# Last chunk of the first MLP: both token halves in one unit, product by product in turns on two PSUM banks

## The edit

`mlp3` now takes both halves of a unit at once. For each weight block and each of the three products, it issues the matmul of half 0 and then that of half 1, into the two banks of the halves, so that two matmuls in a row have the same weights. H0 stays as it was, half after half. The waits go with it: an H unit waits until both halves of the H unit two before it are multiplied, a B unit until both halves of the B unit two before it are added, and each block k of a B unit until half 1 of its H result is split. Both halves' results are signalled behind the last two matmuls. The number of matmuls, the order on the other engines and the buffers are the same.

```diff
-            def mlp3(i, half):
+            def mlp3(i):
                 u = MLP[i]
-                c = slice(half * CHL, (half + 1) * CHL)
+                cols = [slice(half * CHL, (half + 1) * CHL) for half in range(2)]
+                unit = NM * NC + i
                 if u[0] == "H":
-                    n = h3_index(u[1], half)
-                    if n >= H3 + 4:
-                        pe.wait_ge(gu_done, n - 3)
-                    hidden(NM * NC + i, bank[H3_BANKS[n % 4]][:, 0:CHL], x3_hi[:, :, c], x3_lo[:, :, c],
-                           KC * NC + KC * half if u[1] == 0 else None)
+                    ns = [h3_index(u[1], half) for half in range(2)]
+                    if u[1] == 0:
+                        for half in range(2):
+                            hidden(unit, bank[H3_BANKS[ns[half] % 4]][:, 0:CHL], x3_hi[:, :, cols[half]],
+                                   x3_lo[:, :, cols[half]], KC * NC + KC * half)
+                        return
+                    if ns[0] >= H3 + 4:
+                        pe.wait_ge(gu_done, ns[1] - 3)
+                    w_ready(unit)
+                    w = wr[:, w_slot(unit)].rearrange("p s (k n) -> p s k n", k=KC)
+                    n = 0
+                    for k in range(KC):
+                        for a, x in ((0, x3_hi), (0, x3_lo), (1, x3_hi)):
+                            for half in range(2):
+                                mm = pe.matmul(bank[H3_BANKS[ns[half] % 4]][:, 0:CHL], w[:, a, k], x[:, k, cols[half]],
+                                               start=(n == 0), stop=(n == 3 * KC - 1))
+                                if n == 3 * KC - 1:
+                                    mm.then_inc(h_done, 1)
+                            n += 1
                     return
                 g, m = u[1:]
-                n = b3_index(g, m, half)
-                if n == B3:
+                ns = [b3_index(g, m, half) for half in range(2)]
+                if ns[0] == B3:
                     bank_free(NM * NC - 2)
                     bank_free(NM * NC - 1)
-                elif n >= B3 + 4:
-                    pe.wait_ge(y_first, firsts(n - 4))
-                    pe.wait_ge(y_added, adds(n - 4))
-                slots = [(h3_index(4 * g + k, half) - H3) % (2 * NG) for k in range(4)]
-                back(NM * NC + i, bank[Y3_BANKS[n % 4]][:, 0:CHL], [g3_hi[:, x] for x in slots], [g3_lo[:, x] for x in slots],
-                     [h3_index(4 * g + k, half) + 1 for k in range(4)])
+                elif ns[0] >= B3 + 4:
+                    pe.wait_ge(y_first, firsts(ns[1] - 4))
+                    pe.wait_ge(y_added, adds(ns[1] - 4))
+                w_ready(unit)
+                w = wr[:, w_slot(unit)].rearrange("p s (k n) -> p s k n", k=4)
+                n = 0
+                for k in range(4):
+                    pe.wait_ge(g_split, h3_index(4 * g + k, 1) + 1)
+                    slots = [(h3_index(4 * g + k, half) - H3) % (2 * NG) for half in range(2)]
+                    for a, gs in ((0, g3_hi), (0, g3_lo), (1, g3_hi)):
+                        for half in range(2):
+                            mm = pe.matmul(bank[Y3_BANKS[ns[half] % 4]][:, 0:CHL], w[:, a, k], gs[:, slots[half]],
+                                           start=(n == 0), stop=(n == 11))
+                            if n == 11:
+                                mm.then_inc(yb_done, 1)
+                        n += 1
...
             for i in range(NM):
-                for half in range(2):
-                    mlp3(i, half)
+                mlp3(i)
                 if i == EARLY - 1:
```

## The computation

```python
def _moe_ref(x, w_in, w_out):            # n_tokens, d_model, d_ff = (2304, 512, 2048)
    h = x @ w_in
    g = h * (1.0 / (1.0 + np.exp(-h)))
    return (g @ w_out).astype(np.float32)

def _moe2_ref(x, w_in, w_out, g_ln):     # d_ff = 1024
    h = x @ w_in
    h_max = np.max(h, axis=-1, keepdims=True)
    e = np.exp(h - h_max)
    sm = e / (np.sum(e, axis=-1, keepdims=True) + 1e-09)
    solu = h * sm
    mu = np.mean(solu, axis=-1, keepdims=True)
    var = np.mean((solu - mu) ** 2, axis=-1, keepdims=True)
    ln = (solu - mu) / np.sqrt(var + 1e-06) * g_ln
    return (ln @ w_out).astype(np.float32)
```

## Baseline

| | before |
|---|---|
| median time, us | 843.25 (842.37 to 846.09) |
| profiled execution, its span, us | 843.3 |
| PE busy | 813.6 us, 96%, x4520 |
| PEld (weight loads) busy | 691.5 us, 82%, x4520 |
| DVE busy | 536.2 us, 64% |
| ACT busy | 401.8 us, 48% |
| POOL busy | 339.1 us, 40% |
| matmuls of H units, all chunks (L1463), share of the chain | 23% |
| matmuls of B units, all chunks (L1475), share of the chain | 22% |

### Its profile

The page is one execution under the profiler, slowest core; times in us unless marked ns, Lnnn a source line. Parts: engine busy times, 40 slices in busy tenths (PEclk is TensorE's granted clock), DMA queues, the critical chain, the costliest instruction groups (busy, mean ns, idle before and its releaser), DMA issues.

```text
span 843.3 us, 13042 instructions
## 1 busy us (share of the span) xinstructions
PE 813.6 (96%) x4520; PEld 691.5 (82%) x4520; DVE 536.2 (64%) x1022; ACT 401.8 (48%) x896; POOL 339.1 (40%) x370
## 2 busy tenths in 40 slices
PE   5878899999999999999999999999999999999997
PEld 4666788888888888888888799999998888888886
DVE  6999686696965766875765341434445666666664
ACT  5979676675755654656645423514202222222222
POOL 6899487767654654655445122403200000000000
PEclk8989999999999999999999999999999999999999
DMA  6622357658566455355353375334200000000000
GB/s 168 179 63 66 109 182 258 227 199 270 179 217 201 129 182 184 112 189 174 125 160 129 128 283 194 129 128 129 88 1 14 26 25 24 13 25 25 25 13 37
DMA packets 67479, 105.62 MB, mean 125 GB/s; under 512 B 29024, under 2 KB 40288, under 8 KB 67168
## 3 DMA queue, kind: packets, MB, share of 16 engines
q1 hardware_dynamic: 67120, 104.85, 38.2%
q10 hardware_dynamic: 304, 0.05, 0.0%
HBM read 83.38 MB, written 21.50 MB: 124 GB/s over the span
## 4 chain that ended last, share of the span: by engine, by line
PE 87%; DVE 7%; ACT 2%; DMA 1%; POOL 1%; SPq 1%; issue 1%; POOLq 0%; ACTq 0%
PE banks L1463 23%; PE banks L1475 22%; PE banks L1533 12%; PE banks L1605 12%; PE banks L1439 5%; PE banks L1412 5%; PE banks L1362 3%; DVE pt_lo L1099 2%; PE banks L1594 2%; PE banks L1368 1%; DVE neg_max L1081 1%; PE banks L1429 1%; DMA q_raw<-in_q_t 1%; DVE k_lo L1043 1%; SPq L552 1%
## 5 line engine op out<-in xcount | busy, mean ns | idle before, releaser
L1475 PE MATMUL banks<-g_hi,wr 128*128 128x512 f32 (+1 forms) x640 | 196.2, 375 | 0.8 <-issue 0.4
L1475 PEld LDWEIGHTS banks<-g_hi,wr 128*128 128x128 f32 x640 | 118.5, 188 | 15.8 <-POOL g_lo L730 0.8
L1463 PE MATMUL banks<-xc_hi,wr 128*128 128x512 f32 x384 | 130.7, 401 | 0.0
L712 POOL TENSOR_SCALAR prob<-prob,inv_sum,gate_all 128x576 f32<-128x576 f32 (+2 forms) x144 | 106.4, 749 | 39.7 <-DVE inv_sum L1092 39.7
L1475 PE MATMUL banks<-g_lo,wr 128*128 128x512 f32 (+1 forms) x320 | 117.6, 367 | 0.0
L730 POOL TENSOR_TENSOR g_lo<-gu,g_hi 128x512 fp32r<-128x512 f32 x48 | 63.7, 1326 | 119.3 <-ACT g_hi L857 119.1
L815 ACT ACTIVATE pt_hi<-banks 128x512 fp32r<-128x512 f32 x144 | 71.6, 519 | 51.8 <-PE banks L1412 50.1
L790 POOL TENSOR_TENSOR st<-st 128x1 f32<-128x1 f32 x18 | 9.9, 549 | 209.1 <-DVE st L1277 209.1
L1099 DVE TENSOR_TENSOR pt_lo<-banks,pt_hi 128x512 fp32r<-128x512 f32 x144 | 81.7, 586 | 8.1 <-ACT pt_hi L815 7.0
L808 ACT ACTIVATE prob<-banks,neg_max 128x576 f32<-128x576 f32 (+2 forms) x144 | 78.2, 549 | 14.7 <-DVE neg_max L1081 11.1
L1463 PEld LDWEIGHTS banks<-xc_hi,wr 128*128 128x128 f32 x384 | 72.7, 189 | 14.3
(11 more groups left out here) (130 smaller groups left out, 1768.7 us busy)
## 6 DMA issues: line engine op xcount, KB each, us to landing
wr<-split_w SPq DMA_DIRECT2D x96, 512.0 KB, 3.4
split_w<-wr SPq DMA_DIRECT2D x32, 512.0 KB, 4.2
k_raw<-in_k_t SPq DMA_DIRECT2D x16, 288.0 KB, 3.2
out<-o SPq DMA_DIRECT2D x18, 256.0 KB, 2.0
q_raw<-in_q_t SPq DMA_DIRECT2D x16, 256.0 KB, 2.8
vm_raw<-in_v_main SPq DMA_DIRECT2D x16, 256.0 KB, 3.4
wr_raw<-in_w_in SPq DMA_DIRECT2D x16, 256.0 KB, 3.9
wr_raw<-in_w_out SPq DMA_DIRECT2D x16, 256.0 KB, 3.7
```

Of the source, the lines that this page charges most:

```text
L712: pool.tensor_scalar(pr, pr, inv_sum[i % 2][:, columns(t, h)], gate, ALU.mult, ALU.mult).then_inc(prob_done, 1)
L1463: mm = pe.matmul(out_bank, w[:, a, k], x[:, k], start=(i == 0), stop=(i == 3 * KC - 1))
L1475: mm = pe.matmul(out_bank, w[:, a, k], g, start=(i == 0), stop=(i == 11))
```

## Measured

Change in run time: +0.80%.

The changed kernel takes 850.93 us (median of 4 runs, 848.99 to 851.19) against 842.86 us for the kernel before (median of 4 runs, 842.37 to 846.09). The ratio of the runs is 1.0080, 95% interval 1.0065 to 1.0095: 6.7 us slower, between 5.5 and 8.0 us. The two medians by themselves lie 8.1 us apart.

A forecast was written before the change was run, and what follows sets the result against it. The prediction took TensorE to bound the last chunk, paced by columns and not weight loads; waits of 1.2 and 4.0 us sum to 5.2 us more, giving 848.4 us, range 845.0 to 850.5.

The forecast's parts named there:

- Equal weights bring nothing: Last chunk, TensorE: columns set the pace at 0.45 ns each, every weight load stays, so no gain is expected.
- The way to the other side: Weight loads set the pace; the second equal one is cheaper: 160 ns, 9.6 us saved, 838.5 us; over 0.5% faster 0.07.
- The wait behind the last hidden-layer unit (H15): Ahead of B(3,0)'s last block: half 1 split about 4.3 us behind H15, matmuls cover 3.1 us; TensorE waits 1.2 us.
- The wait ahead of unit 31: Unit 31 waits whole for unit 29's half 1 add: 1.9 us later plus 2.08 us of matmuls, 4.0 us more.
- The sum, 1.2 + 4.0 = 5.2 us: Last chunk: the waits behind H15 and ahead of unit 31 add up to 5.2 us, giving 848.4 us.
- Nothing is won back: Behind the last chunk's waits TensorE bounds what follows, so the whole 5.2 us stays in the time.

The follow-up runs named there:

- a second profile of the changed kernel: The changed kernel run once more with no edit, beside the kernel before: 852.85 us (5 runs), ratio 1.0098 (1.0084 to 1.0112).

## Review

### Why the prediction was right, and which term it lacked

The forecast was slower, 848.4 us or 5.2 us more, in a range of 845.0 to 850.5 us. Measured were 6.7 us more by the ratio (1.0080, interval 1.0065 to 1.0095), which on the 843.25 us that the forecast started from is 850.0 us. The changed kernel's own median, 850.93 us, lies 0.4 us above the range. The direction and the mechanism were right; the sum lacked a term of 1.57 us or more.

**Main cause.** The changed kernel is slower because TensorE waits 4.40 us ahead of the last of the chunk's 32 units, where it waited 0.41 us, and then runs that unit's 24 matmuls partly at half clock, 5.97 us instead of 4.40. These two are 5.56 of the 6.89 us that the last chunk is longer. TensorE waits for a bank that VectorE frees by one add, and that add stands in VectorE's program behind 8.0 us of work on the second MLP. In the kernel before it stood there too, but, beside TensorE's work, it came 1.9 us earlier, and only the last 12 matmuls waited. With that add moved ahead of this work, and nothing else changed, the last chunk went from 146.19 to 139.96 us (139.30 before the change) and the kernel took 845.93 us, from 1.0080 to 1.0014 of the time before.

**Equal weights bring nothing: right.** The forecast read 0.45 ns a column at 384 and at 512 columns and held the columns, not the weight loads, for what sets the pace. 96 matmuls took 16.64 us in either order. With 320 columns instead of 384 and the same loads, a matmul took 147 ns instead of 173. The way to the other side, 9.6 us won from a cheaper second load, did not show at all. (Its time, 838.5 us, is also 0.3 us off its own sum, 848.4 - 9.6 = 838.8; nothing hangs on that.)

**The wait behind the last hidden-layer unit (H15), forecast 1.2 us: right, and less simple than told.** It measured 1.33 us, 1.03 us idle and 0.30 us to restart. The forecast laid it to the way of H15's half 1 through ScalarE, VectorE and GpSimd, 4.3 us, against 3.1 us of matmuls that the output unit behind it, B(3,0), can do first. The chain shows just that, from 607.82 to 612.13 us. But with B(3,0) alone put back to half after half (851.16 us) the wait stayed, 1.38 us, since half 0 is late too and then has only 1.6 us of matmuls ahead of it. With H15 alone put back (850.96 us) it went, to 0.21 us.

**The wait ahead of unit 31, forecast 4.0 us more: right.** It measured 3.99 us more. Its two parts are seen apart: with the unit two before (whose half 0 lets VectorE's work start) alone put back to half after half, 847.93 us, the wait was 1.91 us shorter, forecast 1.9; with the last unit alone put back, 848.75 us, 2.08 us of its matmuls ran within the wait, forecast 2.08.

**The sum, 1.2 + 4.0 = 5.2 us: this step was short of a term.** It took the matmuls behind a wait to run as fast as those ahead of it. They do not: the granted clock was 0.50 for about 3.4 us behind the pause, and the 24 matmuls lost 1.57 us. With 24 filler matmuls, whose results nobody reads, put into the wait, so that TensorE never stood still for long, the clock stayed at 1.00, the unit's own 24 took 4.40 us and the last chunk was 1.58 us shorter (849.87 us as a whole, not told apart from the changed kernel). In a second profile of the changed kernel the loss was 2.07 us. With the 1.57 us the measured terms of the first profile sum to 6.89 us, all that the last chunk is longer there, and inside the interval of the ratio (5.5 to 8.0 us). The trace of the kernel before had it to read: in its first part TensorE stood still for 2.96 us, the clock fell near the end of that pause, and it was 0.50 for over 6 us.

```profile
53.88 0.34 PE L1403 MATMUL banks<-ident,phi 64*128 64x64 f32 x1 [2.96 <-POOL phi L702]
```

```profile
54.00:60.00 6.00, 6.00 (x28) 4.84 (x28) 4.91 (x14) 4.19 (x9) 5.92 (x9) 0.50 0.46 131
```

The forecast hit its range with this term missing because the range reached 2.1 us above the sum; that much was room for the unknown, not foresight.

**Nothing is won back: right.** From the end of the chunk's last unit to the end of the kernel it was 211.3 to 211.5 us in every profile, before the change and after, so each microsecond lost in the last chunk stayed in the time.

What stays open: the changed kernel's median is 8.1 us over the other's in the first comparison, 8.9 us in the second, and the last chunk accounts for 6.9 and 7.4 us in the profiles. The runs without a profile may have lost more at half clock than these two, since the loss varies. The rest can only lie ahead of the last chunk, in code that is the same in both kernels. The chunk started between 492.53 and 493.55 us in the two profiles with the units as before and between 489.51 and 494.52 us in the eleven with units in turns, with a granted clock of 0.85 to 0.91 in the first 60 us in the four looked at there. That shows no later start for the changed kernels, and too few profiles to exclude one of a microsecond.

### What to carry to other kernels

Merging two halves into one unit makes both results late and both waits whole: before doing it, look for every place where a consumer follows at once, or where another engine's long work stands between the two halves' releases, and put the release ahead of that work. Read from a stretch with cut columns whether weight loads that look busy all the time cost anything at all; here they cost nothing, so sharing them could win nothing. When a change puts a pause of a few microseconds into TensorE's stream, add the slow matmuls behind it to the price, and look in the trace before for what the clock did behind pauses of that length.

### What the runs showed of the hardware

In the last chunk the granted clock stayed at 1.00 over the wait of 1.03 us behind H15, and fell to 0.50 behind or within every longer pause: 2.31, 2.49, 4.39 and 4.40 us. That is no rule for the length of a pause: in the first 100 us the clock stayed at 1.00 over one of 1.65 us (27.3 us, the kernel before) and fell within one of 1.31 us that came 0.5 us behind another of 0.92 us (89.9 us, the changed kernel).

```profile
90.07 0.88 PE L1412 MATMUL banks<-ident,prob 128*128 128x128 f32 x3 [1.31 <-DVE pt_lo L1099]
```

```profile
90.00:91.00 1.00, 0.93 (x5) 0.96 (x6) 0.97 (x4) 0.47 (x2) 0.23 (x1) 0.50 0.04 16
```

The cost of a fall was not in proportion to the pause and not the same twice: 1.43 us for 2.31 us, 1.35 us for 2.49 us, and 1.57, 2.07, 2.54 and 2.60 us for 4.4 us. The more of the time behind the restart was at half clock, the more it cost: some 3.4 us of it for 1.57 us, 4.5 us for 2.07 us, 5.6 us for 2.54 us. Where a step has to be found that is worth a few tenths of a microsecond, as the 0.41 us here, the chain over a fixed stretch was repeatable to some 0.03 us where the clock stayed up, while whole times of one kernel differed by up to 5.5 us from run to run.
